# Fused attention and two MLPs: query tiles of a head pair without zero padding, score matmuls over 64 rows instead of 128

## What was changed

The query tile loses its dimension of heads and its zeros: one tile of 128 partitions holds both heads' queries. One copy and one subtraction of 128 partitions take the place of two of 64, and are placed in the turn where the first half stood. The four memsets of the zeros go. The three products of a score unit read partitions 0 to 63 or 64 to 127 of the query and key tiles. In the two tail units a semaphore increment stands between the wait and the matmuls. The bf16 mask product keeps its 128 rows.

```diff
--- before.py
+++ after.py
@@ -213,7 +213,7 @@
 
 
             k_t = [sb(att, f"k_t{i}", [P, 2, S], F32R) for i in range(2)]
-            q_t = [sb(att, f"q_t{i}", [P, 2, 2, S], F32R) for i in range(2)]
+            q_t = [sb(att, f"q_t{i}", [P, 2, S], F32R) for i in range(2)]
             probs = [sb(att, f"probs{i}", [P, P_LEN]) for i in range(STEP)]
             neg_max = [sb(att, f"neg_max{i}", [P, TILES + 1]) for i in range(STEP)]
             den = [sb(att, f"den{i}", [P, TILES]) for i in range(STEP)]
@@ -273,9 +273,7 @@
                 cols = slice(0, FULL * P) if u < 2 else slice(FULL * P, S)
                 w = cols.stop - cols.start
                 if u != 1:
-                    for hh in range(2):
-                        part = slice(hh * D, hh * D + D)
-                        both.append((bank[part, 0:w], q_t[par][part, 0, hh, cols], q_t[par][part, 1, hh, cols]))
+                    both.append((bank[:, 0:w], q_t[par][:, 0, cols], q_t[par][:, 1, cols]))
                 if u != 0:
                     o = 0 if u == 1 else w
                     both.append((bank[:, o:o + w], k_t[par][:, 0, cols], k_t[par][:, 1, cols]))
@@ -328,10 +326,13 @@
                     pe.wait_ge(qkt_lo, p * 3 + 3)
                 if not (first and u < 3):
                     pe.wait_ge(z_done, n * S_USES + u - 2)
+                    if rows(i) < P:
+                        apart(pe)
                 qs = slice(i * P, i * P + rows(i))
                 ks = slice(c0, c0 + w)
-                q_hi, q_lo = q_t[par][:, 0, hh, qs], q_t[par][:, 1, hh, qs]
-                k_hi, k_lo = k_t[par][:, 0, ks], k_t[par][:, 1, ks]
+                own = slice(hh * D, hh * D + D)
+                q_hi, q_lo = q_t[par][own, 0, qs], q_t[par][own, 1, qs]
+                k_hi, k_lo = k_t[par][own, 0, ks], k_t[par][own, 1, ks]
                 dc = i * P - c0
                 nc.tensor.matmul(bank, q_hi, k_hi, start=True, stop=False)
                 nc.tensor.matmul(bank, q_hi, k_lo, start=False, stop=False)
@@ -499,11 +500,9 @@
                         act_exp(act, ns - 1, (gs - 1) % STEP, FULL)
                     if i and has_s:
                         act_exp(act, ns, gs, i - 1)
-                    use, before = qkt_use(b, h, i, last), qkt_use(b, h, i - 1, last)
+                    use = qkt_use(b, h, i, last)
                     if use:
-                        act_qkt(act, *use, part=slice(0, 1) if use[2] == 0 else slice(0, 3))
-                    if before and before[2] == 0:
-                        act_qkt(act, *before, part=slice(1, 2))
+                        act_qkt(act, *use)
                 if vp:
                     act_v(act, *vp)
                 if h:
@@ -522,10 +521,7 @@
                     if use and use[2]:
                         dve_qkt(dve, *use)
                     if before and before[2] == 0:
-                        dve_qkt(dve, *before, part=slice(0, 1))
-                    before = qkt_use(b, h, i - 3, last)
-                    if before and before[2] == 0:
-                        dve_qkt(dve, *before, part=slice(1, 2))
+                        dve_qkt(dve, *before)
                     if i == 1 and h and has_scores(h - 1, last):
                         dve_den(dve, ns - 1, (gs - 1) % STEP)
                 if has_s:
@@ -616,10 +612,6 @@
                 nc.vector.memset(ones[:, :], 1.0)
                 for x in v_raw:
                     nc.vector.memset(x[D:P, :, FULL, :], 0.0).then_inc(v_zeroed, 1)
-                for x in q_t:
-                    for hh in range(2):
-                        other = slice((1 - hh) * D, (1 - hh) * D + D)
-                        nc.vector.memset(x[other, :, hh, :].bitcast(FP32), 0.0)
                 for x in den:
                     nc.vector.memset(x[:, :], 1.0)
                 for i, x in enumerate(probs):
```

## The computation

```python
q, k, v: (4, 8, 576, 64)   s: (4, 8, 576)   D = 64
scores = (1.0 / np.sqrt(D)) * np.matmul(q, k.transpose(0, 1, 3, 2))
cum = np.cumsum(np.maximum(s, 0.0), axis=-1)
bias = -(cum[:, :, :, None] - cum[:, :, None, :])
scores = np.where(causal, -1000000000.0, scores + np.minimum(bias, 0.0))
attn = softmax(scores);  x = matmul(attn, v), heads merged to (2304, 512)
# then twice: silu(x @ w_gate) * (x @ w_val) @ w_out, d_ff = 1536
```

## Baseline

| | |
|---|---|
| time, median of 3 runs | 1209.1 us (1208.86 to 1212.2) |
| span of the profiled execution | 1209.7 us |
| TensorE matmul busy | 1165.0 us (96%) |
| TensorE weight load busy | 1095.3 us (91%) |
| VectorE busy | 810.3 us (67%) |
| ScalarE busy | 611.2 us (51%) |
| GpSimd busy | 159.1 us (13%) |
| attention stage | about 0 to 300 us |

### Its profile

One profiled execution on the slowest core, in us unless ns is written; L12 is line 12 of the kernel. 1 busy time (PEld: TensorE's weight loads), 2 busy tenths in 40 slices (PEclk: granted clock), 3 DMA queues, 4 the chain that ended last, 5 costly groups with the idle time before them and its releaser, 6 DMA issues.

```text
span 1209.7 us, 22115 instructions
## 1 busy us (share of the span) xinstructions
PE 1165.0 (96%) x6868; PEld 1095.3 (91%) x6868; DVE 810.3 (67%) x1608; ACT 611.2 (51%) x1221; POOL 159.1 (13%) x220
## 2 busy tenths in 40 slices
PE   4999999997999999999999999999999999999997
PEld 3787888875999999999999999999999999999997
DVE  6897989985757567585675656656566565565553
ACT  4897989984434344444444433434434444443432
POOL 3455656563000000000000000000000000000000
PEclk9998999996999999999999999999999999999999
DMA  7333333300434444434444444445444454444442
GB/s 184 99 99 85 88 86 94 92 20 18 130 116 119 131 126 134 130 104 139 121 131 130 129 131 123 120 123 157 131 127 145 122 152 130 130 146 127 145 130 62
DMA packets 238851, 142.35 MB, mean 118 GB/s; under 512 B 66448, under 2 KB 213904, under 8 KB 238800
## 3 DMA queue, kind: packets, MB, share of 16 engines
q1 hardware_dynamic: 235776, 135.78, 39.9%
q10 hardware_dynamic: 3024, 5.97, 1.4%
HBM read 136.91 MB, written 4.79 MB: 117 GB/s over the span
## 4 chain that ended last, share of the span: by engine, by line
PE 74%; DVE 1%; ACT 0%; issue 0%; POOLq 0%; POOL 0%; DVEq 0%
PE psum L741 49%; PE psum L776 24%; PE psum L183 0%; DVE rinv L194 0%; DVE gv_sp L702 0%; POOLq L675 0%; DVE u_raw L753 0%; DVE silu L751 0%; ACT u_sp L757 0%; ACT out_sb L786 0%; DVE x_n L723 0%; POOL sq L173 0%; ACT sig L747 0%; DVE xs L728 0%; DVE u_sp L761 0%
## 5 line engine op out<-in xcount | busy, mean ns | idle before, releaser
L741 PE MATMUL psum<-xs,gv_sp 128*128 128x384 f32 x3456 | 625.2, 335 | 1.0 <-DVE gv_sp L702 1.0
L741 PEld LDWEIGHTS psum<-xs,gv_sp 128*128 128x128 f32 x3456 | 604.5, 188 | 8.4 <-issue 1.4
L747 ACT ACTIVATE sig<-psum 128x384 f32<-128x384 f32 x144 | 70.9, 492 | 329.7 <-PE psum L741 329.6
L702 DVE TENSOR_TENSOR gv_sp<-raw_gv,gv_sp 128x1024 fp32r<-128x1024 f32 x144 | 176.7, 1227 | 61.5 <-ACT gv_sp L695 60.9
L751 DVE TENSOR_TENSOR silu<-psum,sig 128x384 f32<-128x384 f32 x144 | 80.0, 556 | 185.3 <-ACT sig L747 185.1
L757 ACT ACTIVATE u_sp<-u_raw 128x384 fp32r<-128x384 f32 x144 | 75.7, 526 | 192.1 <-DVE u_raw L753 192.1
L776 PE MATMUL psum<-wo_sp,u_sp 128*128 128x512 f32 x648 | 161.6, 393 | 0.8 <-DVE u_sp L761 0.8
L776 PE MATMUL psum<-u_sp,wo_sp 128*128 128x384 f32 x864 | 161.3, 334 | 0.0
L695 ACT ACTIVATE gv_sp<-raw_gv 128x1024 fp32r<-128x1024 f32 x144 | 151.2, 1051 | 5.2 <-issue 2.1
L776 PEld LDWEIGHTS psum<-u_sp,wo_sp 128*128 128x128 f32 x864 | 150.8, 188 | 0.0
L776 PEld LDWEIGHTS psum<-wo_sp,u_sp 128*128 128x128 f32 x648 | 120.5, 188 | 23.2 <-DVE u_sp L761 1.3
(11 more groups left out here) (77 smaller groups left out, 942.7 us busy)
## 6 DMA issues: line engine op xcount, KB each, us to landing
raw_gv<-in_moe_w_gate SPq DMA_DIRECT2D x144, 256.0 KB, 3.1
raw_gv<-in_moe_w_val SPq DMA_DIRECT2D x144, 256.0 KB, 3.6
raw_wo<-in_moe_w_out SPq DMA_DIRECT2D x144, 256.0 KB, 2.7
cum_bc<-cum_scratch SPq DMA_DIRECT2D x28, 288.0 KB, 3.3
out<-out_sb ACTq DMA_DIRECT2D x6, 768.0 KB, 3.6
q_raw<-in_q SPq DMA_DIRECT2D x32, 128.0 KB, 2.3
k_raw<-in_k SPq DMA_DIRECT2D x32, 128.0 KB, 2.3
v_raw<-in_v SPq DMA_DIRECT2D x32, 128.0 KB, 2.3
```

Source lines behind the costliest of these rows:

```text
L702: nc.vector.tensor_tensor(gv_sp[par][:, LO, :, :, :].rearrange(flat), raw_gv[par][:, :, :, :].rearrange(flat), gv_sp[par][:, HI, :, :, :]. ...
L741: mm = nc.tensor.matmul(psum[:, gv_bank(par) + a, 0:T], gv_sp[par][:, w, a, c, :], xs[tb][:, x, c, :], start=(c == 0 and (w, x) == PASSES[ ...
```

## Forecast, written ahead of the run

The prediction took TensorE to bound the attention stage, the first 300 us. It added 18 us for entering 64 rows and 2 for leaving, less 5 for saved copies: 15 us more, 1224 us, range 1203 to 1238.

## On the chip

Run time went up by 17.4%.

| | before | after |
|---|---|---|
| time, median | 1209.0 us | 1420.1 us |
| ratio | | 1.1741, 95% interval 1.1724 to 1.1758 |
| span of the profiled execution | 1209.7 us | 1418.7 us |
| matmul busy | 1165.0 us (96%) | 1384.3 us (98%) |
| weight load busy | 1095.3 us (91%) | 1231.5 us (87%) |

The kernel is 211 us slower. The first product of the MLPs starts 208.8 us later, so the loss is in the attention stage alone.

A forecast was written before the change was run, and what follows sets the result against it.

The forecast's parts named there:

- The direction: Whole kernel: slower was given a chance of 0.62, the same 0.13, faster 0.25.
- TensorE bounds the stage: Attention stage, first 300 us: TensorE busy 38.91 of 40 us from 120 to 160 us, VectorE 36.83, ScalarE 36.20.
- a product over half the rows is no shorter: Score matmuls, attention stage: they keep their columns, so half the rows was expected to make none shorter.
- The saved copies: Attention stage: half the q copies go, VectorE 11 us lighter; counted 5 us gained, from start-up and TensorE's waits.
- The switches between products over 128 and over 64 rows: Score units, attention stage: 176 entries at 0.1 us add 18 us; leaving, mostly hidden at the mask product, adds 2.
- one of the forecast's own rows: After the bf16 mask product: a 64-row weight load begins 0.16 us later (124.44 to 124.60), a 128-row one at once.
- rival of the forecast: Attention stage: row change hides in the fp32-to-fp32r drain, lighter VectorE and ScalarE shorten turns: 1202 us; faster 0.25.

## Looking back

### Why the prediction was wrong

The forecast was 1224 us from 1209, in a range of 1203 to 1238, and 1420 was measured. The direction was right.

The main cause of the outcome: with every score product over 64 rows TensorE did not rise from 1.2 to 2.4 GHz in the attention stage for as long as such products came. The kernel before rises 3.5 us after steady work begins. After the change the unchanged transposes of 128 columns took 428 ns instead of 290 on average, and the clock rose only at about 487 us, 9 us after the last 64-row score product. With the rows alone changed, and zero padding and copies as before, the kernel took 1416.1 us (one execution); with everything but the rows changed it took 1208.8 us.

What the clock took and what the switches between 128 and 64 rows took can be told apart. With 64 rows in 21 of the 32 heads, and 128-row heads at the start and at the head of each batch so that the array could rise, the kernel took 1225.1 us: 15.4 us for 21 heads, 0.73 each. For 32 heads that makes some 23 us (an estimate from that run). The other 188 or so of the 211 us are the clock. The time that TensorE spends on one head of the software pipeline, its turn, shows it: the same turn took 14.84 us after the change (196.01 to 210.85 us), 8.51 us over 64 rows at 2.4 GHz in the kernel with 21 such heads (88.41 to 96.92 us), and 7.97 us over 128 rows in the kernel before (119.61 to 127.58 us).

Point by point:

- The forecast said that TensorE bounds the stage and that a product over half the rows is no shorter. Both were right: with the copies cut alone nothing was gained, and 512 columns took 0.39 us over 128 and over 64 rows, in one kernel at the full clock.
- The saved copies were put at a gain of 5 us. They were worth at most 2.4 us: the ratio without the change of rows was 0.9991 (0.998 to 1.0002). This term was too large; VectorE and ScalarE had slack, as the forecast itself said.
- The switches between products over 128 and over 64 rows were put at 20 us, as 0.1 us for entering 64 rows and almost nothing for leaving. At the full clock entering measured 0.18 us and leaving 0.08, which for 192 score units would be 50 us; one of the forecast's own rows had 0.16 us for entering. The whole came to some 23 us, because part was given back: where 64-row transposes and the products of a head that lies in the other half of the rows ran together, five transposes and three products started within 0.38 us instead of 0.74, and elsewhere a switch filled a time in which TensorE had waited for VectorE. The mechanism was right; that the sum came close is in part luck.
- The step that failed is one that was never written down: every term was a duration at 2.4 GHz. The forecast took the clock of the kernel before as given, although its trace had stretches at 1.2 GHz behind pauses of 2.12 and 1.71 us (near 104 and 171 us), and asked only what the change adds at a fixed clock. What it left at nothing measured some 188 us. No rival of the forecast had a lower clock in it either.

The Trainium skill, "TensorE: Matmul & The Clock Gate", Part 1, has the gate follow how busy the array has been, with sustained matmuls releasing it. By that rule the stage after the change should have run at 2.4 GHz, at some 1232 us (1209 and the 23 us of the switches). The trace of the changed kernel disagrees: TensorE was busy 40.00 of 40 us in one stretch after another and its rows kept the lengths of 1.2 GHz, so the measurement decides. Busy time as the profile counts it did not foretell the rise. Part 4 of the same page of the Trainium skill says that a transpose does not count as TensorE work in the same way for the clock. The traces neither bear this out nor refute it. From 480.98 us on the changed kernel ran transposes and value products alone for 5.4 us at 1.2 GHz, and it rose during the first of the eight products of the RMS norm that followed. But the kernel before, which has no score product over 64 rows, took about as long over the same instructions: its clock fell near 274.2 us and rose near 281.1, during the sixth of the eight. No run here takes the transposes away.

What is not settled is what in the 64-row work holds up the rise. With one product of three over 64 rows (1309.1 and 1326.8 us) the first rise came after 27 us and one low stretch lasted 106 us. With as many switches and 64-row products of only 32 columns (1268.9 us) it came after 6.8 us, and four kernels whose score products are all over 128 rows at the start needed 3.5 to 6.2 us. So no hold-up of the first rise by the switches alone shows; that they lengthen a later low stretch is hinted at by mean granted clocks down to 0.973, and not shown. Whether it is the 64-row columns or the missing 128-row ones, and what the gate counts, no run tells.

### What to carry to other kernels

Before rows of a contraction are cut to what holds data, ask what keeps TensorE's clock up: here 128-row products with half of their rows zero were worth some 188 us of clock, and took no longer than 64-row ones (0.39 us for 512 columns). Check the clock by the distance between the starts of products of known columns, ahead of trusting a column that says 1.00. If 64-row products are wanted, let the array rise on 128-row work first, and again behind each pause: 21 of the 32 heads over 64 rows then cost 15 us, where all 32 without that cost 211. In this kernel they gain nothing either way.

### What the runs showed of the hardware that was not expected

- What the clock does depends on where it stands: work that does not raise it still holds it. The same turns over 64 rows ran at 2.4 GHz, for up to 51 us on end, where the array had risen on 128 rows, and at 1.2 GHz for over 450 us where it had not.
- The granted clock in the profile is 1.00 up to the first change that is recorded. A mean of 0.994 stood beside a stage that ran at 1.2 GHz until about 487 us.
- Transposes in rows 0 to 63 and products in rows 64 to 127 ran interleaved. TensorE in the changed kernel:

```profile
206.30 0.42 PE L394 MATMUL psum<-ident,probs 64*128 64x64 f32 x2
206.41 0.50 PE L337 MATMUL psum<-k_t,q_t 64*64 64x288 f32 x1
206.51 0.42 PE L394 MATMUL psum<-ident,probs 64*128 64x64 f32 x2
206.71 0.44 PE L338 MATMUL psum<-k_t,q_t 64*64 64x288 f32 x1
...
206.95 0.44 PE L339 MATMUL psum<-k_t,q_t 64*64 64x288 f32 x1
```

All five transposes and all three products start within 0.65 us at 1.2 GHz. In the kernel before, at the same clock, they follow one another, and the third product starts 1.21 us after the first transpose (108.78 to 109.99 us). Such interleaving shows only for heads in the upper half; for a head in the lower half the third product starts 1.07 us after the first transpose.
